# Two mixture-of-experts layers on one core: a new order of row work and weight splits in the first tiles, three-step splits later, and weights in eight transfers

**Trace summary.** One profiled execution on the slowest core, in us unless ns is written; L12 is line 12 of the kernel. 1 busy time (PEld: TensorE's weight loads), 2 busy tenths in 40 slices (PEclk: granted clock), 3 DMA queues, 4 the chain that ended last, 5 costly groups with the idle time before them and its releaser, 6 DMA issues. The chain is left out here.

```text
span 1496.7 us, 26648 instructions
## 1 busy us (share of the span) xinstructions
PE 1179.4 (79%) x7793; PEld 1065.5 (71%) x7794; DVE 754.8 (50%) x1334; ACT 485.3 (32%) x931; POOL 500.6 (33%) x478
## 2 busy tenths in 40 slices
PE   0006776646887479999999935899999999999997
PEld 0004676635887368899999935798888989899996
DVE  7989699987222775422222159724253342522221
ACT  4107544256333422323232332222222222222221
POOL 2108535257222124323222200234243343433331
PEclk9999988877988589999999967899999999999999
DMA  9202673313665333111110043123414132311110
GB/s 291 52 0 90 180 234 80 84 60 99 179 187 157 127 101 115 33 34 34 37 37 24 7 142 120 43 85 114 141 63 141 55 131 91 99 61 59 54 38 1
DMA packets 107144, 137.57 MB, mean 92 GB/s; under 512 B 60710, under 2 KB 82941, under 8 KB 106576
## 3 DMA queue, kind: packets, MB, share of 16 engines
q1 hardware_dynamic: 87248, 89.54, 19.8%
q0 software_dynamic: 15520, 37.89, 8.1%
q10 hardware_dynamic: 4320, 9.44, 1.9%
HBM read 100.66 MB, written 35.78 MB: 91 GB/s over the span
## 5 line engine op out<-in xcount | busy, mean ns | idle before, releaser
L1177 PE MATMUL G<-WH,hH 128*128 x688 | 240.8, 350 | 10.6 <-DVE hL L1545 10.6
L1177 PE MATMUL G<-WLr,hH 128*128 x688 | 233.9, 340 | 0.0
L1177 PE MATMUL G<-WH,hL 128*128 x688 | 233.7, 340 | 0.0
L1161 PE MATMUL G<-WH,xH 128*128 x516 | 214.6, 416 | 16.9 <-DVE xL L1538 11.4
L1266 ACT ACTIVATE hH<-TH 128x512 fp32r<-128x512 f32 x172 | 93.5, 596 | 355.9 <-PE TH L1186 355.9
L1161 PE MATMUL G<-WH,xL 128*128 x516 | 206.6, 400 | 0.0
L1161 PE MATMUL G<-WLr,xH 128*128 x516 | 206.4, 400 | 0.0
L1271 ACT ACTIVATE room<-G 128x512 f32<-128x512 f32 x172 | 102.8, 598 | 279.6 <-PE G L1161 279.6
L1092 POOL DMA_INDIRECT xg<-x,idx x86 | 109.1, 1269 | 215.1 <-PE TX L1148 111.5
L1538 DVE TENSOR_TENSOR xL<-TX,xH 128x384 fp32r<-128x384 f32 x86 | 47.8, 556 | 244.6 <-ACT xH L1261 243.1
L1177 PEld LDWEIGHTS G<-WH,hH 128*128 128x128 f32 x688 | 130.3, 189 | 12.8 <-issue 12.7
(11 more groups left out here) (276 smaller groups left out, 2054.8 us busy)
## 6 DMA issues: line engine op xcount, KB each, us to landing
WL<-in_moe_w_dram SPq DMA_DIRECT2D x20, 1536.0 KB, 6.6
k_scaled<-stage SPq DMA_DIRECT2D x32, 288.0 KB, 2.1
WL<-in_moe_w_dram ACTq DMA_DIRECT2D x6, 1536.0 KB, 10.5
WL<-in_a_re_dram SPq DMA_DIRECT2D x16, 288.0 KB, 5.3
WL<-in_a_im_dram SPq DMA_DIRECT2D x16, 288.0 KB, 6.1
WL<-in_q_dram SPq DMA_DIRECT2D x2, 2304.0 KB, 12.8
x<-xrow SPq DMA_DIRECT2D x32, 144.0 KB, 3.1
out_dram<-zero SPq DMA_DIRECT2D x1, 4608.0 KB, 14.5
```

The lines of the kernel that those rows point to most:

```text
L1161: m = pe.matmul(G1[j][:], x[:, k * 128:(k + 1) * 128], w[:, bass.ds(slot, 1), at], start=(n == 0), stop=(n == 3 * KD - 1))
L1177: m = pe.matmul(G2[:, 0:DM], x[:, k * 128:(k + 1) * 128], w[:, bass.ds(slot, 1), at], start=(n == 0), stop=(n == 3 * KF - 1))
```

**Old kernel.**

| | before |
|---|---|
| median of three runs | 1494.45 us (1493.86 to 1495.89) |
| profiled execution | 1498.39 us, span 1496.7 us |
| TensorE matmul busy | 1179.4 us (79%) |
| VectorE busy | 754.8 us (50%) |
| ScalarE busy | 485.3 us (32%) |
| GpSimd busy | 500.6 us (33%) |
| TensorE busy, 560 to 870 us (layer 1) | 306.28 us |
| TensorE busy, 960 to 1100 us (layer 2) | 136.55 us |

**Task.**

```python
def _moe_ref(x, ...):                      # layer 1, one expert per row
    for e in range(E):
        mask = e_idx == e
        h = np.maximum(x[mask] @ w1[e], 0.0)          # 384 -> 1024
        out[mask] = gate_w[mask, None] * (h @ w2[e])  # 1024 -> 384

def _moe2_ref(x, ...):                     # layer 2, two experts per row
    for e in range(E):
        for k in range(2):
            mask = top2[:, k] == e
            h = np.maximum(x[mask] @ w1[e], 0.0)
            out[mask] += top2_w[mask, k, None] * (h @ w2[e])
```

**Modification.** A load of an expert's weights becomes eight transfers, four column blocks of w1 and four row blocks of w2. For later experts each transfer waits until the one ahead of it has landed; for the three experts at the start of layer 2 the four of w1 go together and then the four of w2; in attention all eight are issued at once. The counts on the weights' semaphore grow with it. In the first tiles of both layers VectorE's order of first splits, row work and `jobs` changes. Later experts' splits, two steps a tile (the second after xL in layer 1, after hL in layer 2), become three in both layers: w1 whole before xL, w2's high part before y, w2's rest after hL.

```diff
-LOADED = 32
+SHARES = 4
+LOADED = 2 * 16 * SHARES
...
-def load_expert(sp, WL, s_w, G, w1, w2, paced=True):
+def load_expert(sp, WL, s_w, G, w1, w2, paced=True, alone=False):
...
-    for n, (to, of) in enumerate(((to1, w1_v), (to2, w2_v))):
-        if G and n == 0 or paced:
+    for n in range(2 * SHARES):
+        if G and n == 0 or alone or paced and n == SHARES:
             sp.wait_ge(s_w, LOADED * G + 16 * n)
-        sp.dma_start(to, of).then_inc(s_w, 16)
+        if n < SHARES:
+            part = slice(n * F // SHARES, (n + 1) * F // SHARES)
+            sp.dma_start(to1[:, :, part], w1_v[:, :, part]).then_inc(s_w, 16)
+        else:
+            part = slice((n - SHARES) * KF // SHARES, (n - SHARES + 1) * KF // SHARES)
+            sp.dma_start(to2[:, part], w2_v[:, part]).then_inc(s_w, 16)
...
-                    load_expert(sp, WL, s_w, e0 + e, *experts)
+                    load_expert(sp, WL, s_w, e0 + e, *experts, alone=True)
...
-            def in_split(t, part):
-
-
-                of, high, low = PARTS[part]
+            def in_split(t, step):
+
+
                 e = dve.value_load(job[0:1, 0, bass.ds(t, 1)], min_val=0, max_val=NE)
                 with dve.If(e):
                     slot = dve.value_load(job[0:1, 1, bass.ds(t, 1)], min_val=0, max_val=RW - 1)
-                    w1_there = dve.value_load(job[0:1, 2, bass.ds(t, 1)], min_val=16, max_val=LOADED * (e0 + NE))
                     at = bass.ds(slot, 1)
-                    if part == 0:
+                    if step < 2:
+                        w1_there = dve.value_load(job[0:1, 2, bass.ds(t, 1)], min_val=16, max_val=LOADED * (e0 + NE))
+                    of, high, low = PARTS[min(step, 1)]
+                    if step == 0:
                         dve.wait_ge(s_w, w1_there)
-                    else:
-                        dve.wait_ge(s_w, w1_there + 16)
-                    dve.tensor_copy(WH[:, at, of], WL[:, at, of]).then_inc(high, 1)
-                    dve.wait_ge(high, e)
-                    dve.tensor_tensor(WLr[:, at, of], WL[:, at, of], WH[:, at, of].bitcast(F32),
-                                      ALU.subtract).then_inc(low, 1)
+                    elif step == 1:
+                        dve.wait_ge(s_w, w1_there + LOADED // 2)
+                    if step < 2:
+                        dve.tensor_copy(WH[:, at, of], WL[:, at, of]).then_inc(high, 1)
+                    if step != 1:
+                        dve.wait_ge(high, e)
+                        dve.tensor_tensor(WLr[:, at, of], WL[:, at, of], WH[:, at, of].bitcast(F32),
+                                          ALU.subtract).then_inc(low, 1)
...
-            def tile(t, before, n1, n2):
-                if before and n1:
+            def tile(t, before, n1, n2, between=None, split=True):
+                if before and n1 and split:
                     in_split(t, 0)
                 if n2:
                     x_t(t + 2, True)
-                if before and n1 and first:
+                if between:
+                    first_split(*between)
+                if before and n1 and split:
                     in_split(t, 1)
                 y_(t, before)
                 if n1:
                     h_t(t + 1)
-                if before and n1 and not first:
-                    in_split(t, 1)
+                if before and n1 and split:
+                    in_split(t, 2)
 
             first_split(0, 0)
             x_t(0, False)
             first_split(0, 1)
-            first_split(1, 0)
             x_t(1, True)
             h_t(0)
-            first_split(1, 1)
-            jobs()
+            first_split(1, 0)
             tile(0, False, True, True)
             first_split(2, 0)
-            first_split(2, 1)
-            with dve.Fori(1, NT - 2) as t:
+            tile(1, True, True, True, between=(1, 1), split=False)
+            jobs()
+            tile(2, True, True, True, between=(2, 1))
+            with dve.Fori(3, NT - 2) as t:
                 tile(t, True, True, True)
```

More of the change, by code:

```diff
@@ L1237, in high_part @@
                 for n, (of, high, low) in enumerate(PARTS):
-                    act.wait_ge(s_w, LOADED * (G + 1) - (0 if first or n else 16))
+                    act.wait_ge(s_w, LOADED * (G + 1) - (0 if first or n else LOADED // 2))
                     act.activation(WH[:, G % RW, of], WL[:, G % RW, of], ACT.Copy).then_inc(high, 1)
@@ L1510, in jobs @@
                 step(dve.tensor_copy(job[:, 1, :], jt[:, 2, :]))
-                step(dve.tensor_scalar(jt[:, 3, :], jt[:, 1, :], float(LOADED), float(LOADED * (e0 + 1) - 16), ALU.mult, ALU.add))
+                step(dve.tensor_scalar(jt[:, 3, :], jt[:, 1, :], float(LOADED), float(LOADED * (e0 + 1) - LOADED // 2), ALU.mult, ALU.add))
                 step(dve.tensor_copy(job[:, 2, :], jt[:, 3, :]))
                 dve.nop().then_inc(s_job, 1)
-            def in_split(t, part):
-                of, high, low = PARTS[part]
+            def in_split(t, step):
                 e = dve.value_load(job[0:1, 0, bass.ds(t, 1)], min_val=0, max_val=NE)
```

**Predicted.** Both expert layers were taken as bound by TensorE, so only its idle time counts. Terms of +15 (layer 1), -6 (moved jobs, freed gathers) and +4 (weight waits, ScalarE issues) made +13: 1507 us, range 1498 to 1518.

**Outcome.** New time over old: 1.0075, so slower.

| | before | changed |
|---|---|---|
| median | 1496.34 us (8 runs) | 1507.07 us (8 runs) |
| ratio to before | | 1.0075, 95% interval 1.0059 to 1.0091 |
| profiled execution | 1498.39 us, span 1496.7 us | 1511.42 us, span 1509.7 us |

A forecast was written before the change was run, and what follows sets the result against it.

The forecast's parts named there:

- the prediction's chain: Layer 1's start: tiles 0, 1, 2 belong to experts 0, 1, 2, each needing its own splits, which move behind row work.
- +15 in layer 1: Layer 1: about 15 us of TensorE waiting plus 2 at the lower clock, less 2 from three-step splits.
- expert 1's first product: Layer 1: expert 1's first half is split after hL of tile 0, so this product begins 4 us later.
- its second: Layer 1: expert 1's second half waits for the rows of tile 3, holding its second product some 4.5 us.
- expert 2's second: Layer 1: expert 2's second half also comes behind jobs, another 5 to 6 us.
- The three-step splits: Layer 1: splitting later experts' weights in three steps gives back 2 us.
- The lower clock: Layer 1: TensorE loses 2 us more where it resumes at the lower clock after waits.
- the moved jobs: Layer 2's first tiles, which share one expert: jobs moved behind tile 1 removes about 2 us.
- gathers freed by the quarters: Layer 2: paced quarter transfers let row gathers through, which may remove most hL waits, about 4 us.
- waiting on the weights: Layer 2: eight quarters take an estimated 30 us, second half wanted some 31 us after issue; perhaps 2 us of waiting.
- additional issues on ScalarE: Attention: more issues on ScalarE cost +2 us.

**Why the prediction was right, and which terms were mis-sized.**

**The cause.** The changed kernel is slower because in layer 1 VectorE's new order puts the first splits of experts 1 and 2 behind the row work, while tiles 1 and 2 already need them. TensorE waits 4.96, 5.00, 4.69 and 7.86 us for four splits, 22.5 us against 5.5 before, and layer 1 grows from 361.3 to 380.4 us. With the old order put back in layer 1 alone, the kernel takes 1485.66 us, ratio to before 0.9931; with the new order in layer 1 as the only change, 1517.74 us, ratio 1.0144. So the prediction's chain held: every expert owns at least one tile, the single 5.50 us wait of the kernel before sits at the third tile's first product and ends with a split, hence tiles 0, 1 and 2 belong to experts 0, 1 and 2. That one row, read with the table of tiles, told that layer 1's data leaves no room to postpone these splits, and the forecast of 1507 us with +15 in layer 1 came out at 1507.07 with +19.0 there. The way and the cause were foreseen; that the figure was met to 0.1 us is luck. The forecast added 13 us to 1494.45; the medians of eight are 1496.34 and 1507.07, so the start was 1.9 us too low and the sum 2.3 too high, and within the sum terms that missed by 3 to 4 us partly cancelled.

**The terms in layer 1.** The prediction gave expert 1's first product 4 us of delay (the wait grew from 0.90 to 4.96), 4.5 us to its second (4.69), and 5 to 6 us to expert 2's second (7.86). In all it put 15 us to waiting, and 16.0 were measured. The last delay was too small because `jobs`, from 576.57 to 582.20, stands ahead of tile 4's xL, which ran at 583.55, and the split behind that from 584.0 to 587.4. The three-step splits were to give back 2 us. With the old order put back in layer 1, the layer takes 359.4 us against 361.3 in the kernel before, 2.0 less, and two 1.1 us waits on hL are absent; this is steps and transfers together. With the new order and two transfers for an expert it takes 378.1 us, against 381.7 with two steps, so the three steps alone may give more and the eight transfers take some of it; no run settles that.

**The lower clock was under-priced.** It was put at 2 us. Each answer below is layer 1, from its first product to layer 2's first routing matmul: length, then busy time and instructions of TensorE's matmuls and weight loads, VectorE, ScalarE and GpSimd, the granted clock, DMA share and GB/s. The changed kernel:

```profile
524.75:905.11 380.36, 341.57 (x1920) 310.75 (x1920) 125.14 (x186) 105.93 (x222) 101.14 (x92) 0.94 0.16 49
```

The changed kernel with the old order in layer 1:

```profile
522.37:881.75 359.38, 336.72 (x1919) 307.12 (x1920) 125.44 (x186) 105.91 (x222) 100.54 (x92) 0.96 0.17 52
```

Of the 21.0 us between them 16.1 are idle time of TensorE, and 4.9 are longer busy time for the same matmuls, at a granted clock of 0.94 against 0.96; up to 605 us, where the waits are, it is 0.82 against 0.92. The kernel before and the same kernel with the new order in layer 1 differ alike: 16.3 us of idle time and 4.1 of busy time (336.45 to 340.50). A product that begins after such a wait runs its first matmuls at the lower of two levels, 1.2 GHz (in the changed kernel granted 0.50 from 537.89 to 543.20, 0.63 us each, 0.43 us apart), and the rest at 2.4 GHz (granted 1.00 from 543.90 to 549.00, 0.40 us, 0.23 us apart). The prediction paid this once; the kernel had four waits where it had one. The Trainium skill (TensorE: Matmul & The Clock Gate, Part 1) has the same two levels, and the idle engine falling to the lower one; the trace agrees. That the longer busy time is the clock is read from these rows, not tried in a run of its own; the changed kernel with two transfers for an expert, with the same waits, is busy for 339.40 us, so the price is 3 to 5 us.

**Layer 2: the sum right, two terms larger than said, with opposite signs.** The prediction had -2 for the moved jobs, -4 for gathers freed by the quarters, +2 for waiting on the weights, -4 together; the tiles of layer 2 took 4.3 us less. The parts are these. With the new order in layer 2 as the only change the tiles took 542.9 us against 545.7: -2.8. With the changed kernel's two transfers for an expert in place of eight they took 548.3: the new order together with three steps, so the three steps cost 5.5, by the difference; no run changed them alone. With eight transfers they took 541.4: the quarters save 7.0. These differences are clear of the spread: two kernels with the same program in layer 2 took 545.7 and 545.1 us there, and two others 541.4 and 542.0. The prediction's reason for the saving, row gathers let through, held: under a load of 1536 KB VectorE waited 6.95 us for the gather of summed rows, with quarters 4.05, and a gather of the rows of a coming tile landed 4.9 us after its issue, with quarters 4.2 (the median is 3.1). Its reason for the cost, weights that come late, did not: a quarter landed in 3.2 us (median; 3.7 was estimated), and no split of w2 in layer 2 waited for weights. What comes in its place is a wait of about 0.9 us before the second product in each of the five tiles where VectorE splits a later expert's weights, at which the trace names no releaser ("issue"). There a gather of rows lands late because its issue on GpSimd took 4.43 us, and 3.05 with two steps; the section on the hardware has the rows. The Trainium skill (DMA: Bandwidth & Descriptors, Bandwidth) advises transfers of 1 MiB and more; for layer 2 of this kernel 384 KB pieces, slower as a stream (3.2 us each, four for one of 6.7), were the better ones, since the load had time and the gathers had not. In layer 1, where no summed rows are gathered, TensorE's waits are the same with two transfers and with eight.

**Attention.** The prediction gave +2 us to the additional issues on ScalarE. Layer 1's first product starts at 524.75 and 522.37 us in the two kernels with eight transfers, and at 524.04 to 526.80 us in the four with two: no cost is seen, though 2 us would hardly stand out from that spread.

**What a version of this change keeps.** With layer 1's order left as it was, the changed kernel is faster than the kernel before by 0.69% (0.9931, 0.9909 to 0.9953).

**What to carry to other kernels.**

Before work is moved in an in-order engine's program, ask of each consumer at what instant it needs the result with this data; a single wait in the trace, with its releaser, may tell which expert a tile belongs to, and the same order that costs 21 us in one layer gains 2.8 in the next, where the first tiles share an expert. Price an idle bottleneck engine with the slower clock that follows: here 3 to 5 us on 16 us of waits. A load that had time was better sent in pieces, one after another, where small gathers that TensorE waits for share the DMA engines: 7 us over five loads. And where a wait is put down to one engine, look at what else stands ahead in the waiting engine's own program: here it was a gather that no row of the wait names.

**What the runs showed of the hardware.**

A gather's issue on GpSimd takes 1.00 us, but 3.05 and 4.43 us when VectorE is in a split. GpSimd in the kernel before, where w1's copy and subtraction run from 1031.82 to 1036.98 us:

```profile
1034.80 3.05 POOL L1092 DMA_INDIRECT xg<-x,idx  x1 [0.30 <-issue]
```

This one was issued during the subtraction alone and ended 0.9 us after it. In the changed kernel w2's copy follows closely on w1's subtraction:

```profile
1047.28 3.36 DVE L1539 TENSOR_TENSOR WLr<-WL,WH  x1
1048.46 4.43 POOL L1098 DMA_INDIRECT xg<-x,idx  x1 [0.30 <-issue]
...
1051.02 1.75 DVE L1536 CAST WH<-WL  x1
...
1056.93 0.44 PE L1183 MATMUL G<-WH,hH 128*128 x1 [0.89 <-issue]
```

The gather's issue takes 4.43 us and ends at 1052.89, 0.1 us after the copy; with its 6.5 us to landing the rows are there at 1055.0, and their transposes start at 1055.55, just ahead of the wait. A late gather holds back TensorE's instruction stream, which takes the transposes and then two register loads before the next product. The traces of the six kernels bear this out: in layer 2, from its third tile on, 41 gathers landed less than 1.5 us before their transposes began, and the product behind those started 1.86 to 2.11 us after the landing each time, after waits of 0.12 to 1.32 us; behind all other gathers no wait is above 0.22 us. The 41 hold the five waits of about 0.9 us that come with three steps, where the longer issue leaves 0.5 to 0.7 us between landing and transposes against 2.0 with two steps, and the five of 0.8 to 1.3 us in each kernel with 1536 KB transfers that the trace puts down to hL. No run moved a gather alone to try it.

The Trainium skill (SBUF — State Buffer, Who interferes with whom) says that VectorE with a copy in a two-port mode, or with two inputs in SBUF against a GpSimd instruction that reads SBUF, keeps GpSimd out for the whole instruction. Both rows agree in time (0.9 us after the subtraction, 0.1 us after the copy), if the gather's issue, whose indices (idx) lie in SBUF, counts as one that reads it; in which mode the copy ran no row shows. The same section reports a probe in which a `tensor_tensor` did not stall DMAs; here one held back the issue of an indirect gather, 3.05 us for 1.00, and the measurement decides.
